# A two-layer fp32 MoE kernel behind an FFT: order of products within a slice, and pacing of GpSimd's preparation in the last tile of layer one

**Profiler page.** How to read it: one execution, slowest core, us unless ns; L and a number is a source line. 1 busy time by engine, 2 the same in 40 slices (tenths; PEclk the granted TensorE clock), 3 DMA queues, 4 the chain that set the end, 5 groups by cost and what they waited for, 6 DMA issues and landing times.

```text
span 960.5 us, 12324 instructions
## 1 busy us (share of the span) xinstructions
PE 945.6 (98%) x4394; PEld 786.4 (82%) x4394; DVE 794.7 (83%) x904; ACT 676.6 (70%) x920; POOL 172.6 (18%) x184
## 2 busy tenths in 40 slices
PE   7999999999999999999999999999999999999998
PEld 7887888888888888887888888888888888888887
DVE  5489998998998998899788788879779878877676
ACT  3379998998998999998755555555546555555554
POOL 3467431332322541046000000000000000000000
PEclk9999999999999999999999999999999999999999
DMA  9611030310212447032210110010011011000101
GB/s 238 173 40 50 15 140 1 110 44 39 73 45 99 143 154 312 28 121 77 77 40 0 44 44 1 3 47 39 0 44 44 1 39 44 0 1 1 44 1 39
DMA packets 12654, 59.02 MB, mean 61 GB/s; under 512 B 1922, under 2 KB 3102, under 8 KB 9008
## 3 DMA queue, kind: packets, MB, share of 16 engines
q1 hardware_dynamic: 8576, 32.26, 10.2%
q0 software_dynamic: 4016, 25.97, 7.3%
HBM read 34.32 MB, written 23.89 MB: 61 GB/s over the span
## 4 chain that ended last, share of the span: by engine, by line
PE 92%; DVE 3%; DMA 2%; ACT 2%; issue 1%; SPq 0%; DVEq 0%; ACTq 0%
PE ACC L660 9%; PE ACC L661 9%; PE ACC L662 9%; PE ACC L626 9%; PE ACC L627 8%; PE ACC L631 8%; PE PQ L606 8%; PE PQ L607 8%; PE PQ L608 8%; PE PQ L559 2%; PE PQ L582 2%; PE PQ L581 2%; PE PQ L580 2%; PE PQ L510 2%; PE PQ L588 2%; PE PQ L587 2%
## 5 line engine op out<-in xcount | busy, mean ns | idle before, releaser
L626 PE MATMUL ACC<-Gh,W 128*128 128x512 f32 x372 | 146.0, 392 | 3.7 <-DVE Gl L997 3.6
L627 PE MATMUL ACC<-Gl,W 128*128 128x512 f32 x372 | 143.8, 387 | 0.0
L997 DVE SCALAR_TENSOR_TENSOR Gl<-G,Gh 128x1024 fp32r<-128x1024 f32 (+1 forms) x96 | 122.4, 1275 | 21.4 <-ACT Gh L784 20.9
L974 DVE SCALAR_TENSOR_TENSOR G<-H,G 128x1024 f32<-128x1024 f32 (+1 forms) x96 | 127.7, 1330 | 1.0 <-ACT G L807 1.0
L999 DVE TENSOR_TENSOR Gl<-G,Gh 128x1024 fp32r<-128x1024 f32 (+1 forms) x94 | 113.0, 1202 | 17.5 <-ACT Gh L786 17.0
L786 ACT ACTIVATE Gh<-G 128x1024 fp32r<-128x1024 f32 (+1 forms) x96 | 100.3, 1045 | 36.1 <-DVE G L989 30.5
L660 PE MATMUL ACC<-Gh,W 128*128 128x512 f32 (+1 forms) x324 | 124.7, 385 | 0.4 <-DVE Gl L1101 0.4
L662 PE MATMUL ACC<-Gh,W 128*128 128x512 f32 (+1 forms) x324 | 124.5, 384 | 0.0
L661 PE MATMUL ACC<-Gl,W 128*128 128x512 f32 (+1 forms) x324 | 124.5, 384 | 0.0
L989 DVE SCALAR_TENSOR_TENSOR G<-H,G 128x1024 f32<-128x1024 f32 (+1 forms) x95 | 114.5, 1205 | 3.2
L631 PE MATMUL ACC<-Gh,W 128*128 128x512 f32 x372 | 113.5, 386 | 0.0
(11 more groups left out here) (128 smaller groups left out, 1820.6 us busy)
## 6 DMA issues: line engine op xcount, KB each, us to landing
w_scratch<-stage POOLq DMA_DIRECT2D x4, 1792.0 KB, 7.2
xr<-in_x SPq DMA_DIRECT2D x16, 384.0 KB, 13.4
raw<-in_w POOLq DMA_DIRECT2D x24, 256.0 KB, 5.0
W3a<-w_scratch POOLq DMA_DIRECT2D x3, 1792.0 KB, 11.0
y_scratch<-y_st SPq DMA_DIRECT2D x5, 1024.0 KB, 5.7
y_in<-y_scratch SPq DMA_DIRECT2D x5, 1024.0 KB, 4.8
out_y<-y_st SPq DMA_DIRECT2D x5, 1024.0 KB, 3.8
w_scratch<-stage POOLq DMA_DIRECT2D x4, 1024.0 KB, 4.9
```

The lines of the kernel that those rows point to most:

```text
L626: mm(o, W2[:, f, 0, sl], Gh[:, j, c:c + w], start=f == 0, stop=False)
L627: mm(o, W2[:, f, 0, sl], Gl[:, j, c:c + w], start=False, stop=False)
L974: stt(G[:, j, 0:n], H[:, j, 0:n], 0.0, G[:, j, 0:n], ALU.max, ALU.add).then_inc(g_ready, 1)
L997: stt(Gl[:, j, 0:n], G[:, j, 0:n], bias, f32(Gh[:, j, 0:n]), ALU.add, ALU.subtract).then_inc(lo_ready, 1)
```

**Old kernel.**

| | before |
|---|---|
| time, median of 3 runs | 961.22 us (960.31 to 965.15) |
| the profiled execution: time, span | 962.28 us, 960.5 us |
| granted TensorE clock, mean | 0.998 |
| PE busy | 945.6 us (98%) |
| PEld / DVE / ACT / POOL busy | 786.4 / 794.7 / 676.6 / 172.6 us |
| chain that ended last | PE 92%, DVE 3%, DMA 2%, ACT 2%, issue 1% |

**Computes.**

```python
x = real(fft(fft(x, axis=1), axis=2))        # x: 2 x 3008 x 256, taken as 6016 tokens
h = x @ moe_w_in                             # 256 x 2048
g = where(h > 0, h, exp(min(h, 0)) - 1)      # ELU
x = g @ moe_w_out                            # 2048 x 256
h = x @ moe2_w_in
g = max(h, 0) + alpha * min(h, 0)            # alpha per feature
y = g @ moe2_w_out
```

**Change tried.** Two things. (1) In `down1` the products with the remainder of the data (`Gl`) come last: TensorE waits for `Gh` at first, does the eight products of both halves of d_model that need only `Gh`, then waits for `Gl` and does the four with it. In the first and the last slice of a tile it does so by half of d_model: four products, wait for `Gl`, two products, then the other half. The number of products is the same. (2) For the last tile, the load of `y_in` is issued ahead of the store of tile 4's result, once TensorE is past the `up1` products of tile 4, and not behind that store. GpSimd's operations on `y_in` are tied one by one to slices 2 to 16 of the last tile (`at_slice(r)` waits until r of its 16 slices are through `up1`), and most subtractions are cut in two halves of 256 columns.

```diff
             for t in range(NT - 1):
                 if t + 2 < NT:
                     sp.wait_ge(up_done, NF * (t + 1))
                     load_e(t + 2)
                     load_u(t + 2)
+                else:
+                    sp.wait_ge(up_done, NF * (NT - 1))
+                    sp.wait_ge(y_stored, 16 * (NT - 2))
+                    load_y(0, TW)
                 store(y_dram, t, t + 1, TW)
-            sp.wait_ge(up_done, NF * (NT - 1))
-            sp.wait_ge(y_stored, 16 * (NT - 1))
-            load_y(0, TW)
...
-            def sum0(q, a, b):
-                gp.wait_ge(up_done, NF * LAST + 2 * Y0_ORDER.index(q) + 2)
-                chain(gp.tensor_tensor(YT[0][q][:, :], a, b, ALU.subtract))
-            def parts0(q, src):
-                gp.wait_ge(up_done, NF * LAST + 2 * Y0_ORDER.index(q) + 2)
-                chain(hi_of(ys0(q, 0), src))
-                gp.tensor_tensor(ys0(q, 1), src, f32(ys0(q, 0)), ALU.subtract).then_inc(y0_ready, 1)
+            def at_slice(r):
+                gp.wait_ge(up_done, NF * LAST + r)
+            def half(ap, h):
+                return ap[:, h * TW // 2:(h + 1) * TW // 2]
+            def sum0(q, a, b, halves=(0, 1)):
+                for h in halves:
+                    chain(gp.tensor_tensor(half(YT[0][q], h), half(a, h), half(b, h), ALU.subtract))
+            def hi0(q, src):
+                chain(hi_of(YS[0][q][:, 0, :], src))
+            def lo0(q, src, halves=(0, 1)):
+                for h in halves:
+                    ins = gp.tensor_tensor(half(YS[0][q][:, 1, :], h), half(src, h), half(f32(YS[0][q][:, 0, :]), h), ALU.subtract)
+                    if h == 0:
+                        chain(ins)
+                    else:
+                        ins.then_inc(y0_ready, 1)
...
-            parts0(0, y_block(1, 1))
-            sum0(4, y_block(1, 2), y_block(1, 1))
-            sum0(5, y_block(2, 2), YT[0][4][:, :])
-            parts0(4, YT[0][4][:, :])
...
+            at_slice(2)
+            hi0(0, x11)
+            lo0(0, x11, (0,))
+            at_slice(3)
+            lo0(0, x11, (1,))
+            at_slice(4)
+            sum0(4, x12, x11)
+            at_slice(5)
+            hi0(4, yt[4])
+            at_slice(6)
+            sum0(5, x22, yt[4])
...
+            at_slice(15)
+            lo0(6, yt[6])
+            at_slice(16)
+            hi0(2, x22)
+            lo0(2, x22)
...
-                pe.wait_ge(lo_ready, s + 1)
+                pe.wait_ge(hi_ready, s + 1)
...
-                for d in range(ND):
+                by_half = f in (0, NF - 1)
+                def rounded(d):
                     if f == 0 and s:
                         pe.wait_ge(yp_ready, ND * (s // NF - 1) + d + 1)
                         pe.wait_ge(ym_ready, ND * (s // NF - 1) + d + 1)
                     sl = slice(d * PT, (d + 1) * PT)
                     for sign, w in ((0, TW), (1, m)):
-                        o = ACC[:, sign * ND + d, 0:w]
-                        c = sign * TW
+                        o, c = ACC[:, sign * ND + d, 0:w], sign * TW
                         mm(o, W2[:, f, 0, sl], Gh[:, j, c:c + w], start=f == 0, stop=False)
-                        mm(o, W2[:, f, 0, sl], Gl[:, j, c:c + w], start=False, stop=False)
+                        mm(o, W2[:, f, 1, sl], Gh[:, j, c:c + w], start=False, stop=False)
+                def remainder(d):
+                    sl = slice(d * PT, (d + 1) * PT)
                     for sign, w in ((0, TW), (1, m)):
-                        o = ACC[:, sign * ND + d, 0:w]
-                        c = sign * TW
-                        ins = mm(o, W2[:, f, 1, sl], Gh[:, j, c:c + w], start=False, stop=f == NF - 1)
-                    if f == NF - 1 and d == 0:
-                        ins.then_inc(acc0_done, 1)
-                ins.then_inc(down_done, 1)
+                        o, c = ACC[:, sign * ND + d, 0:w], sign * TW
+                        ins = mm(o, W2[:, f, 0, sl], Gl[:, j, c:c + w], start=False, stop=f == NF - 1)
+                    return ins
+                rounded(0)
+                if not by_half:
+                    rounded(1)
+                pe.wait_ge(lo_ready, s + 1)
+                ins = remainder(0)
+                if f == NF - 1:
+                    ins.then_inc(acc0_done, 1)
+                if by_half:
+                    rounded(1)
+                remainder(1).then_inc(down_done, 1)
```

More of the change, by code:

```diff
@@ L311, in load_y @@
                     sp.dma_start(d[:, 1, :, 0:m], s[:, 1, :, 0:m]).then_inc(y_loaded, 16)
-            load_y(0, TW)
+            for t in range(NT - 1):
+                if t + 2 < NT:
+                    sp.wait_ge(up_done, NF * (t + 1))
+                    load_e(t + 2)
+                    load_u(t + 2)
+                else:
+                    sp.wait_ge(up_done, NF * (NT - 1))
+                    sp.wait_ge(y_stored, 16 * (NT - 2))
+                    load_y(0, TW)
+                store(y_dram, t, t + 1, TW)
             for n in range(len(W4_CUTS) - 1):
@@ L463, in _ @@
             gp.dma_start(f32(W3b[:, :, :, :, :]), w3_dram[:, NP - 2:NP, :, :, :]).then_inc(w3_loaded[3], 16)
-            def ys0(q, part):
-                return YS[0][q][:, part, :]
-            def sum0(q, a, b):
-                gp.wait_ge(up_done, NF * LAST + 2 * Y0_ORDER.index(q) + 2)
-                chain(gp.tensor_tensor(YT[0][q][:, :], a, b, ALU.subtract))
-            def parts0(q, src):
-                gp.wait_ge(up_done, NF * LAST + 2 * Y0_ORDER.index(q) + 2)
-                chain(hi_of(ys0(q, 0), src))
-                gp.tensor_tensor(ys0(q, 1), src, f32(ys0(q, 0)), ALU.subtract).then_inc(y0_ready, 1)
@@ L478, in _ @@
-            gp.wait_ge(y_loaded, 16)
-            parts0(0, y_block(1, 1))
-            sum0(4, y_block(1, 2), y_block(1, 1))
-            sum0(5, y_block(2, 2), YT[0][4][:, :])
-            parts0(4, YT[0][4][:, :])
[L483 to L489, removed]
+            def at_slice(r):
+                gp.wait_ge(up_done, NF * LAST + r)
@@ new lines, in _ @@
+            gp.wait_ge(y_loaded, 16)
+            x11, x12, x21, x22 = y_block(1, 1), y_block(1, 2), y_block(2, 1), y_block(2, 2)
+            yt = [YT[0][q][:, :] for q in range(NQ7)]
+            at_slice(2)
[9 more added lines that the diff above has]
+            sum0(5, x22, yt[4])
+            at_slice(7)
@@ new lines, in _ @@
+            lo0(4, yt[4])
+            at_slice(8)
+            sum0(3, x21, yt[5])
+            at_slice(9)
+            hi0(5, yt[5])
+            lo0(5, yt[5], (0,))
+            at_slice(10)
+            lo0(5, yt[5], (1,))
+            hi0(3, yt[3])
+            at_slice(11)
+            lo0(3, yt[3])
+            at_slice(12)
+            hi0(1, x21)
+            lo0(1, x21, (0,))
+            at_slice(13)
+            lo0(1, x21, (1,))
+            sum0(6, x22, x12, (0,))
+            at_slice(14)
@@ L492, in _ @@
+            sum0(6, x22, x12, (1,))
+            hi0(6, yt[6])
+            at_slice(15)
[3 more added lines that the diff above has]
+            lo0(2, x22)
             gp.wait_ge(ysl_ready, NQ7 * (LAST - 1))
```

**Outcome.** The kernel needs nearly the same time, 0.45% less.

With the change the kernel took 959.34 us (median of 11 runs, 956.39 to 963.18). The kernel before took 963.79 us (median of 11 runs, 960.31 to 965.23). The ratio is 0.9955, interval 0.9943 to 0.9967: 4.3 us less, between 3.2 and 5.5. The first three of these runs of before, from which the forecast started, had a median of 961.22 us.

A forecast was written before the change was run, and what follows sets the result against it. TensorE was taken to bound the kernel nearly everywhere; 3.9 us back in the last tile and 1.3 us elsewhere made 5.2 us, so 961.0 less 5.2 gave 955.8 us, range 953.4 to 959.2.

The forecast's parts named there:

- the cause: Last tile of layer one: dense GpSimd work slows VectorE's L974 to 2.17 us from 1.08, so TensorE loses about 4.2 us.
- the starting level: Whole kernel before the change: taken as 961.0 us, from which the forecast gain was subtracted.
- the seam: Start of layer two: last operand, ready only after slice 16, costs nothing, its product standing near the first pair's end.
- the sum: Whole kernel: 3.9 us back in the last tile and 1.3 us elsewhere, 5.2 us in all.
- A gain of over 0.5%: Whole kernel: faster by over 0.5%, given a chance of 0.58.
- a loss of 4.2 us in the last tile: Twelve down slices of the last tile: 50.44 us against 46.2 undisturbed; 3.9 of the 4.2 us expected back.
- 1.5 us of waits elsewhere in layer one: Outside the last tile: small waits for VectorE's remainder, with restarts estimated at 1.5 us; 1.3 us expected back.
- The two acts of the change: Layer one: eight products ahead of the remainder wait give some 1.7 us tolerance; GpSimd's work is spread over 14 slices.
- Pacing: Last tile: GpSimd's some 35 us of work spread over 14 slices, so VectorE's excess per slice falls below its slack.
- The rival: Last tile: VectorE slowed to 4.2 us in all 14 slices, 3.2 us lost; about 960 or 962 us; no separate chance.

**Why the prediction was wrong: the cause held, the starting level, the seam and part of the sum did not.**

The main cause of the 4.3 us is the one that was forecast. In the last tile of layer one GpSimd prepared layer two's operands in one dense block, and this slowed VectorE's operations on two SBUF inputs: the one that makes G took 2.17 us beside GpSimd and 1.08 us alone. TensorE waited for the result. The stretch from the tile's first down product to layer two took 52.89 us (51.79 in a second trace) and 48.52 us with the change. With DMAs in the place of GpSimd's arithmetic, and the order of products as before, it took 48.68 us in one execution: the loss was all GpSimd's.

**The step that failed most is the level from which the forecast subtracted.** The forecast took 961.0 us for the kernel before, from three runs with a median of 961.22, and subtracted 5.2 to get 955.8, at most 959.2. The measured 959.34 lies 3.5 us above the forecast and 0.14 us above that bound. The kernel before had a median of 963.79 us over 11 runs: 2.8 of the 3.5 us are this level, the rest is the gain. From 963.79, a gain of 5.2 us would have given 958.6. The runs of the kernel before sort by the granted TensorE clock: over three later jobs 20 runs with a mean clock of 0.998 have a median of 961.5 us, and 52 runs below that have 964.1 us. By their times, two of the first three were of the faster kind. The third, 965.15 us, was in sight and should have widened the range upwards. The change moves both kinds, to 958.0 and 960.0 us (6 and 24 runs), so its gain is no effect of the clock.

**The gain was forecast as 5.2 us and measured as 4.3 (3.2 to 5.5); two repeats gave ratios of 0.9968 and 0.9964, 3.1 and 3.5 us.** A gain of over 0.5% was called the likeliest outcome; it was 0.45%, 0.33 to 0.57. Term by term, where a down slice is the twelve products for one slice of d_ff:

- The forecast read a loss of 4.2 us in the last tile and expected 3.9 of it back. More came back than was said of that one trace, 4.37 us, and the loss vanished whole. But the 4.2 us was one execution's draw; in the second trace of the kernel before, the change's gain would be 3.3 us. The mean of the two, 3.8 us, is near the forecast.
- It estimated 1.5 us of waits elsewhere in layer one and expected 1.3 back. Up to the 14th down slice the change gains 1.6 us (56.9 against 55.3), more than was said. Then 0.5 us are given back up to the last tile (290.2 to 290.7): at a tile start VectorE also has to copy the old result out of ACC, 1.28 us of work, and TensorE, now ahead, waits for it 1.15 us once and 0.87 us once. Net 1.1 us. Keeping GpSimd silent there left 0.83 and 0.34 us, and moving a copy forward only moved the wait, so the limit seems to be VectorE's and ScalarE's work at that place.
- It held that the last operand, ready only after slice 16, costs nothing, since its product stands late in layer two's first pair. This step failed. The operand was in time, but its preparation fell on VectorE's last `Gl` of the main loop (1.66 us instead of 1.09), and through ScalarE's queue the first seed copy of layer two came 0.57 us later. TensorE's wait for it grew from 0.25 to 0.83 us and layer two took 493.76 us instead of 493.2. With this operand held back until VectorE had ended layer one, it took 493.24 us.

By the stretches the sum is 3.8 + 1.1 - 0.5 = 4.4 us, where the forecast had 3.9 + 1.3. The repeats in time lie about a microsecond under it. The start of the run, ahead of the first down product, varies by several microseconds between executions and hides the rest; that difference stays open.

**The two acts of the change were described as a sum and in part replace one another.** In the last tile GpSimd's part alone gives 48.69 us and the order of products alone 50.08 us, both together 48.52, from 51.79 or 52.89. In time GpSimd's part alone has a ratio of 0.9967, the whole change beside it 0.9968, the order alone 0.9983 (0.9965 to 1.0001). In the trace the order still adds 1.1 us outside the last tile, and with it the wait for one seed copy can grow.

**Pacing does more than was said of it.** The forecast had the interference spread over 14 slices until it lay under VectorE's slack. Behind the new order of products that would have sufficed: with GpSimd's work raised until it was busy for 45.5 of 48.5 us, and G at 1534 ns in place of 1084, the last tile still took 48.53 us. What the change does, though, is mostly to avoid the interference: the mean of the G operation fell from 1484 to 1084 ns, which is its time beside an idle GpSimd (1085 ns in the run with DMAs). Tied to the end of each up slice, GpSimd's 1.56 us or so start together with VectorE's combine, which reads PSUM and isn't slowed (692 ns everywhere), and mostly end before the operations with two SBUF inputs. The Trainium skill, "GPSIMD Engine Reference", section "Specifications", names VectorE instructions with two SBUF inputs among those that contend with GpSimd for shared SBUF interfaces, and the traces agree. The earlier load of `y_in`, without which GpSimd had started 10.4 us into the tile and worked without a gap, was never run without the pacing, so the share of each is open.

**The rival failed.** It said that GpSimd, spread out, would slow VectorE in every slice, to 4.2 us against TensorE's 3.85, for a time of 960 to 962 us. With the change VectorE is busy for 41.7 of the 48.5 us and TensorE waits for none of its `Gl`.

**What to carry to other kernels.**

Work of GpSimd beside a VectorE that has little slack is best released by the event that starts VectorE's PSUM-reading operation, in pieces that end before its operations on two SBUF inputs begin. Here G then took 1084 ns against 1484 with the work in one block; other phases were not tried. And have the data there early, or late work runs in one block however it is tied. Time gained on the bounding engine is kept only up to the next place where another engine sets the pace, so look at each tile start and each seam between here and the end. Before a gain of half a per cent is forecast, take more than three runs of the kernel before, sort them by granted clock, and start from the level that most runs have.

**What the runs showed of the hardware that was not expected.**

Part of the run-to-run spread comes from how long TensorE's clock is down at one place near the start. These are stretches of the kernel before, first trace (busy us of PE, PEld, DVE, ACT, POOL with counts; granted clock; DMA share; GB/s):

```profile
52.00:54.00 2.00, 0.64 (x6) 0.55 (x5) 1.94 (x4) 0.38 (x1) 0.37 (x1) 1.00 0.00 0
...
58.00:60.00 2.00, 2.00 (x6) 1.51 (x6) 0.09 (x1) 1.51 (x3) 1.92 (x3) 0.50 0.00 0
60.00:62.00 2.00, 2.00 (x17) 2.00 (x16) 1.86 (x3) 2.00 (x4) 1.67 (x3) 0.81 0.01 4
```

and of its second trace:

```profile
54.00:56.00 2.00, 2.00 (x14) 2.00 (x13) 1.51 (x3) 1.62 (x2) 0.77 (x2) 0.62 0.05 9
...
62.00:64.00 2.00, 2.00 (x11) 2.00 (x10) 1.87 (x3) 2.00 (x4) 1.76 (x2) 0.50 0.49 135
```

TensorE stands idle for 1.4 us of 52 to 54 us and then does the one-column products for v. During them or just behind them the granted clock falls to 0.5, the lower level of 1.2 GHz: for 3.4 us in the first trace (mean clock of the run 0.998) and for 10.2 us in the second (0.995). The first down product comes at 63.8 and 66.7 us. All twelve traces with the v products in this place show such a fall, of 3.4, 6.8 or 10.2 us, and from the first v product to the first down product it is 10.3, 11.95 or 13.6 us accordingly: 1.6 us for each step. The mean clock of a run, 0.998, 0.996 or 0.995 and 0.994, tells which it was: the runs of the kernel before have medians of 961.5, 963.3 and 964.3 us by it (20, 18 and 34 runs).

What brings the fall stays open. With the v products one up slice later it still came behind them, for 3.4 us. In the other kernel with them there it came twice, for 3.4 us each time: ahead of the v products, in the last 0.6 us of a 2.6 us wait, and again behind them.

That VectorE's copies and `Gl` in a tile where GpSimd is busy nearly all the time need not delay TensorE at all was the other surprise: with GpSimd's work raised, VectorE was busy for 46.5 of 48.5 us with TensorE never waiting.
